# Attention with stationary values and moving, turned, normalised probabilities; q and k handed in transposed; the last expert's second product by rows

## The chip, the core and the metric

The kernel runs on one core of a Trainium2 chip. Its engines are TensorE (PE: matmuls and transposes; PEld its weight loads), VectorE (DVE), ScalarE (ACT), GpSimd (POOL) and SyncE (SP, which here only issues DMAs). Each engine works through its own list of instructions in order and waits on semaphores for the others. The metric is the device time of one execution in microseconds (us).

## What is computed

Three stages follow each other. All data are float32.

```python
# attention: 2 batches x 8 heads, 768 positions, head dimension 64
q_bits = (q @ proj > 0); k_bits = (k @ proj > 0)          # proj: 64 x 6
mask   = bucket(q_bits)[:, None] == bucket(k_bits)[None, :]
scores = where(mask, q @ k.T / 8, -1e9)
attn   = exp(scores - rowmax); attn /= rowsum(attn) + 1e-9
x      = attn @ v                                         # 1536 tokens x 512
# dense layer: w_in 512 x 2048, w_out 2048 x 512
h = x @ w_in;  x = (h * clip(h + 3, 0, 6) / 6) @ w_out
# gate: two of eight experts for each token, noisy logits, softmax of the two
# experts: w1[e] 512 x 1024, w2[e] 1024 x 512
out[mask] += weight * (relu(x[mask] @ w1[e]) @ w2[e])
```

## The kernel before, in words

**Precision.** PE multiplies float32 by splitting each operand into a high part (of type fp32r) and a low part, the rest. A product is then three: high by high, high by low, low by high. In these kernels a high part is made by a copy into a tile of type fp32r and a low part by `low_part` (L1190 to L1193), which subtracts the high part from the value.

**Units and pairs.** Two heads of one batch make a pair; there are 8 pairs, two in each of four bodies (`over_bodies`: the first and last are written out, the middle two are a loop). A unit is 128 queries of one head against its 768 keys: 12 units a pair, 96 in all. The engines run over the units in the same order, each with its own list.

**One unit.** PE computes the scores of unit n+1 (`scores`, L889): four matmuls of 384 columns, in which a mask made of hash bits is part of the contracted rows (`q_hm`, `k_lm`: 64 rows of data and 12 of bits, 76 in all; `q_hl`, `k_hh`: 128 rows). DVE clamps them out of PSUM into the tile `clamped` and keeps each row's extreme (L1245). ACT takes the exponential into `probs` (L706). PE turns `probs` with six 128x128 transposes (`probs_transpose`, L901), ACT and DVE copy one half each out of PSUM (`copy_probsT`, L674 and L1250), and PE multiplies with the turned probabilities stationary and the values moving (`attend`, L913): six matmuls of 96 columns in plain float32, which the trace records as twelve. A column of ones in `v_aug` gives the row sums. Every second unit DVE adds 1e-9, inverts and multiplies (`normalise`, L1256) into `o_nat`.

**Preparation of the next pair.** In the units between, rounds of `prep_round` (PE L874, ACT L652, DVE L1212) prepare the next pair: PE transposes q and k, ACT makes high parts, DVE low parts, PE multiplies by the projection (hashing), DVE makes bits, and POOL spreads the key bits once a pair (`k_bits_round`, L566). SP then places the rows of both heads into the operand tiles with sixteen DMAs (`place_qk`, L422). Two more rounds a pair transpose the outputs into `x0T`, the dense layer's operand.

**The dense layer** walks 48 steps in 3 groups: `up` (L978, 12 products of 512 columns), hard-swish on ACT and DVE, `down` (L990). In its first steps POOL splits the first expert's weights (`split_chunk`, L585). **The experts** take 400 tokens each: 8 chunks of hidden features, w1 then w2. The second product makes the transposed output, which is copied, transposed back on PE (`y_transpose`, L1089), scaled and added (`scale_y`) and scattered to the output by POOL (L620). The line of nearly every product in the trace is L865, that of the helper `products`; tiles tell them apart.

## Time and profile before

| | us |
|---|---|
| median of 3 runs | 988.58 (988.1 to 989.87) |
| the profiled execution, its own time | 987.08 |
| its span in the trace | 985.2 |

| engine | busy us | share of the span | instructions |
|---|---|---|---|
| PE | 894.4 | 91% | 5464 |
| DVE | 535.2 | 54% | 1057 |
| ACT | 391.5 | 40% | 623 |
| POOL | 138.7 | 14% | 113 |

The attention stage lasts to about 327 us of the span, the dense layer to about 619, the experts to the end. Shares of the whole span mix these three stages, so the rows further down are taken from single stretches. Of the chain of work that ended last, 87% is PE's. The mean granted clock of TensorE over the execution is 0.961 of full speed.

### The profile page before, as it was taken

To read this page: it belongs to the slowest core of one execution; us is meant where nothing else is said; L and a number is where in the kernel's file an instruction comes from. 1 tells how busy PE (TensorE), PEld (TensorE's weight loads), DVE (VectorE), ACT (ScalarE), POOL (GpSimd) and SP (SyncE) were. 2 spreads that over 40 slices of the span, in tenths; PEclk is the share of its full clock that TensorE was granted. 3 is DMA by queue.
4 is the path that set the end of the run, shared out by engine and by line. 5 is a ranking of instruction groups with operands and counts; after the bars stand their busy time and mean duration, and the time that the engine had idled before them with its cause. 6 is when DMAs were issued, how large, how long until landed. Compare 5 with 4: busy or idle time off the path is not lost.

```text
span 985.2 us, 15315 instructions
## 1 busy us (share of the span) xinstructions
PE 894.4 (91%) x5464; PEld 831.4 (84%) x5464; DVE 535.2 (54%) x1057; ACT 391.5 (40%) x623; POOL 138.7 (14%) x113
## 2 busy tenths in 40 slices
PE   2999999999999888999999999129999999999993
PEld 1999999999998766888888888129999999999992
DVE  2677777777766477554455444504545546545511
ACT  1455555555554333444444443103333333333310
POOL 1000000000000073000000000260124133132131
PEclk8899999999999999999999999659999999999997
DMA  8575565574550353332333230364456565465121
GB/s 182 114 192 136 146 182 140 140 182 106 138 159 27 119 191 88 104 95 77 94 99 87 85 100 17 150 227 144 148 160 207 144 191 182 142 210 167 39 66 33
DMA packets 110044, 128.40 MB, mean 130 GB/s; under 512 B 47368, under 2 KB 71944, under 8 KB 109984
## 3 DMA queue, kind: packets, MB, share of 16 engines
q1 hardware_dynamic: 93664, 94.84, 35.8%
q0 software_dynamic: 7680, 18.18, 5.6%
q10 hardware_dynamic: 8640, 14.59, 4.3%
q8 instruction: 37, 0.61, 0.3%
q14 instruction: 23, 0.19, 0.1%
HBM read 80.58 MB, written 27.40 MB: 110 GB/s over the span
## 4 chain that ended last, share of the span: by engine, by line
PE 87%; DVE 4%; DMA 2%; issue 2%; SPq 1%; POOL 1%; ACT 1%; DVEq 0%; POOLq 0%; ACTq 0%
PE banks L865 76%; PE banks L908 6%; PE banks L871 2%; PE banks L1100 1%; PE banks L1085 1%; DVE wo_l L1192 1%; SPq L413 1%; DVE wi_l L1192 1%; DMA xs<-x_sorted 1%; DMA wi_raw<-in_moe_w_in_dram 1%; POOL x_sorted L603 0%; DVE g_l L1192 0%; DMA k_nat<-in_k_dram 0%; PE banks L1012 0%; DMA k_lm<-k_bits 0%
## 5 line engine op out<-in xcount | busy, mean ns | idle before, releaser
L865 PE MATMUL banks<-v_aug,probsT 128*128 128x96 f32 x1152 | 144.4, 275 | 2.5 <-DVE probsT L1254 1.4
L865 PEld LDWEIGHTS banks<-v_aug,probsT 128*128 128x128 f32 x1152 | 137.9, 191 | 10.2 <-issue 8.0
L865 PE MATMUL banks<-xT_h,experts 128*128 128x400 f32 x512 | 144.7, 346 | 1.2 <-DVE xT_l L1192 1.2
L865 PE MATMUL banks<-hT_h,experts 128*128 128x400 f32 x512 | 137.4, 349 | 0.0
L706 ACT ACTIVATE probs<-clamped,neg_max 128x768 f32<-128x768 f32 x96 | 89.9, 936 | 110.6 <-DVE clamped L1245 110.6
L1245 DVE TENSOR_SCALAR_CACHE_REDUCE clamped<-banks 128x768 f32<-128x768 f32 x96 | 91.9, 957 | 29.7 <-PE banks L865 25.5
L1467 DVE SCALAR_TENSOR_TENSOR hT_l<-banks,hT_h 128x400 fp32r<-128x400 f32 x64 | 36.7, 574 | 129.3 <-ACT hT_h L810 129.3
L810 ACT ACTIVATE hT_h<-banks 128x400 fp32r<-128x400 f32 x64 | 32.3, 505 | 179.3 <-PE banks L865 179.3
L865 PEld LDWEIGHTS banks<-xT_h,experts 128*128 128x128 f32 x512 | 96.1, 190 | 1.6 <-DVE xT_l L1192 1.5
L865 PEld LDWEIGHTS banks<-hT_h,experts 128*128 128x128 f32 x512 | 92.9, 189 | 0.1
L865 PE MATMUL banks<-xT_l,experts 128*128 128x400 f32 x256 | 88.8, 347 | 0.0
L865 PE MATMUL banks<-hT_l,experts 128*128 128x400 f32 x256 | 88.4, 345 | 0.0
L865 PE MATMUL banks<-k_lm,q_hm 76*128 76x384 f32 x192 | 74.0, 386 | 13.9 <-DMA k_lm<-k_bits 13.9
L1309 DVE SCALAR_TENSOR_TENSOR g_f<-g_f,banks 128x512 f32<-128x512 f32 x48 | 33.0, 687 | 92.4 <-ACT g_f L744 92.3
L865 PE MATMUL banks<-x0T_h,wi_h 128*128 128x512 f32 x192 | 76.5, 399 | 4.8 <-DVE wi_l L1192 3.6
L1254 DVE COPY probsT<-banks 128x384 f32<-128x384 f32 x96 | 53.4, 557 | 48.6 <-PE banks L908 48.5
L865 PE MATMUL banks<-wo_h,g_h 128*128 128x512 f32 x192 | 76.0, 396 | 4.2 <-ACT g_h L750 4.2
L908 PE MATMUL banks<-ident,probs 128*128 128x128 f32 x576 | 78.8, 273 | 0.2 <-ACT probs L706 0.2
L1476 DVE TENSOR_TENSOR experts<-stage_all,experts 128x1024 fp32r<-128x1024 f32 x56 | 68.5, 1224 | 12.8 <-ACT experts L817 12.8
L865 PE MATMUL banks<-x0T_h,wi_l 128*128 128x512 f32 x192 | 75.5, 393 | 0.0
L865 PE MATMUL banks<-x0T_l,wi_h 128*128 128x512 f32 x192 | 75.4, 393 | 0.0
L865 PE MATMUL banks<-wo_l,g_h 128*128 128x512 f32 x192 | 75.3, 392 | 0.0
(185 smaller groups left out, 1472.4 us busy)
## 6 DMA issues: line engine op xcount, KB each, us to landing
stage_all<-in_moe_w_dram SPq DMA_DIRECT2D x56, 512.0 KB, 4.3
wi_raw<-in_moe_w_in_dram SPq DMA_DIRECT2D x48, 256.0 KB, 3.1
wo_raw<-in_moe_w_out_dram SPq DMA_DIRECT2D x48, 256.0 KB, 2.8
x_sorted<-empty_row ACTq DMA_DIRECT2D x7, 1548.0 KB, 6.8
xs<-x_sorted SPq DMA_DIRECT2D x16, 403.1 KB
k_hh<-k_pair_h SPq DMA_DIRECT2D x32, 192.0 KB
stage_all<-in_moe_w_dram SPq DMA_DIRECT2D x4, 1024.0 KB, 5.4
q_nat<-in_q_dram SPq DMA_DIRECT2D x16, 192.0 KB, 3.4
```

The source lines that it names most:

```text
L413: sp.dma_start(tiles[n][h][row:row + D, :].bitcast(FP32), part[h * D:(h + 1) * D, :].bitcast(FP32)).then_inc(aug_ready[n], 16)
L706: nc.scalar.activation(probs[g % 2], clamped[g % 2], ACT.Exp, bias=neg_max[:, g % 2:g % 2 + 1], scale=-1.0).then_inc(probs_ready, 1)
L810: nc.scalar.activation(hT_h[:, n % 2, :], banks[:, n % 2, 0:CAP], ACT.Relu).then_inc(h_high, 1)
L865: ins = mm(o, lhsT, rhs, start=first and n == 0, stop=last and n == len(pairs) - 1)
L871: last = nc.tensor.transpose(banks[:, bank, i * P:(i + 1) * P], blocks(i), ident)
L908: last = nc.tensor.transpose(banks[:, 4 + i // HC, (i % HC) * P:(i % HC + 1) * P], probs[par][:, i * P:(i + 1) * P], ident)
L1192: return nc.vector.scalar_tensor_tensor(out=low, in0=x, scalar=scale, in1=high.bitcast(FP32), op0=ALU.mult, op1=ALU.subtract)
L1245: nc.vector.tensor_scalar(clamped[par].rearrange("p (h n) -> p h n", h=2), banks[:, 2 * par:2 * par + 2, 0:HALF], MASKED, None, ALU.min, A ...
L1254: nc.vector.tensor_copy(probsT[par][:, HALF:S], banks[:, 5, 0:HALF]).then_inc(probsT_dve, 1)
L1309: nc.vector.scalar_tensor_tensor(out=g_f[i % 2], in0=g_f[i % 2], scalar=6.0, in1=banks[:, 4 + i % 2, :], op0=ALU.min, op1=ALU.mult) \
L1467: nc.vector.scalar_tensor_tensor(out=hT_l[:, n % 2, :], in0=banks[:, n % 2, 0:CAP], scalar=0.0, in1=hT_h[:, n % 2, :].bitcast(FP32), op0=A ...
L1476: nc.vector.tensor_tensor(low, piece[k % 4], high.bitcast(FP32), ALU.subtract).then_inc(piece_low, 1)
```

## The change

**Layout of the inputs.** The inputs come laid out differently (on the host, ahead of the launch): q and k of a pair with the 64 features of both heads as 128 rows and the positions as columns, v by pairs, proj padded to 128 columns for q and for k (`proj_f`, 128x2x128), the gate and noise weights in one padded array, and w_in by chunks of 128 features. PE no longer transposes q, k or the outputs.

**Preparation** moves from PE, ACT and DVE to POOL: scaling, high and low parts of q, k and v, the sum of two partial outputs (`add_o`) and the low part of `x0T`. Both hash products of a half (six matmuls) run together at the fifth and sixth step of a pair; DVE's bits come from both at once. `scores` now contracts all 128 rows, with the unused rows of `q_hm` and `k_lm` zeroed by POOL at the start.

**Attention.** ACT's exponential works in place on one of three `probs` tiles and sums the row (`den`). POOL adds 1e-9 (`add_eps`), DVE inverts, POOL multiplies the probabilities (`scale_probs`). PE turns them (`turn`), ACT makes the high part `pT_h`, DVE the low part `pT_l`, both fp32r. Three units make a run of 384 queries of one head; `attend` has the values stationary (`v_hl`: 64 columns of the high part beside 64 of the low part) and the 384 turned queries moving, four matmuls at each step, and accumulates over three steps. The upper and lower 64 rows of the result hold the high and the low values' parts; ACT copies them out and DMAs on ACT's queue (`move_o`) bring the two to the same rows, where POOL adds them.

**Last expert.** Its hidden features are all kept (`lastT_h`, `lastT_l`), and its second product runs afterwards by rows of tokens: 4 tiles of 100 tokens, 8 chunks, 3 products of 512 columns. Its output is not transposed any more.

The diff, cut to its core ("..." stands for lines left out):

```diff
@@ sync: placing @@
-            load_qk(0, 0)
...
-            load_v(0, 0)
-            load_qk(1, 1)
-            place_qk(0, 2, 6, 4, 1)
-            load_qk(2, 0)
+            sp.dma_start(proj_f, proj).then_inc(proj_loaded, 16)
+            load_all(0)
+            load(v_raw, v_in, 0, v_loaded)
+            sp.wait_ge(pads_zeroed, 1)
+            place_qk(0, 0)
+            load_all(1)
@@ gpsimd @@
+            for r in range(2):
+                for h in range(2):
+                    nc.gpsimd.memset(q_hm[r][h][D:P, :].bitcast(FP32), 0.0)
+                    last = nc.gpsimd.memset(k_lm[r][h][D:P, :].bitcast(FP32), 0.0)
...
+            def add_eps(n, i):
+                pool.wait_ge(probs_ready, n + 1)
+                at = slice(i, i + 1)
+                nc.gpsimd.tensor_scalar(den_eps[:, at], den[:, at], 1e-9, None, ALU.add).then_inc(den_ready, 1)
+
+            def scale_probs(n, i):
+                pool.wait_ge(rden_ready, n + 1)
+                nc.gpsimd.tensor_scalar(probs[i], probs[i], rden[:, i:i + 1], None, ALU.mult).then_inc(probs_scaled, 1)
...
+            for n in range(UNITS):
+                pair, c = divmod(n, STEPS)
+                add_eps(n, n % 3)
+                if pair + 1 < PAIRS:
+                    if c == 0:
+                        scale_q(pair + 1)
+                        high_q(pair + 1)
+                    if c == 1:
+                        low_q(pair + 1)
+                    if c == 2:
+                        high_k(pair + 1)
+                    if c == 3:
+                        low_k(pair + 1)
+                    if c == 5:
+                        split_v(0, pair + 1)
+                    if c == 7:
+                        spread_bits(pair + 1, n)
+                    if c == 9:
+                        split_v(1, pair + 1)
+                if pair >= 1:
+                    if c == 2:
+                        add_o(2 * pair - 2)
+                    if c == 4:
+                        low_x0(2 * pair - 2)
+                    if c == 6:
+                        add_o(2 * pair - 1)
+                    if c == 8:
+                        low_x0(2 * pair - 1)
+                scale_probs(n, n % 3)
@@ scalar @@
-                        act.wait_ge(scores_clamped, n + 1)
-                        if not is_first(m) or g >= 2:
-                            act.wait_ge(probsT_ready, 2 * n - 2)
-                        nc.scalar.activation(probs[g % 2], clamped[g % 2], ACT.Exp,
-                                             bias=neg_max[:, g % 2:g % 2 + 1], scale=-1.0).then_inc(probs_ready, 1)
-
+                        exps(n, g % 3)
+                        if copy_in(m, g):
+                            copy_o(m, g - 7)
                         if not is_first(m) or g >= 1:
-                            copy_probsT(n - 1, (g - 1) % 2, is_first(m) and g < 3)
+                            for half in range(2):
+                                high_turned(n - 1, m, g - 1, half)
+                        if copy_in(m, g):
+                            move_o(m, g - 7)
+                        if c in (3, 7) and not (is_first(m) and r == 0):
+                            high_x0(4 * m + 2 * r - (2 if c == 3 else 1))
@@ tensor @@
+            def turn(n, g, young):
+
+                pe.wait_ge(probs_scaled, n + 1)
+                for half in range(2):
+                    if not young:
+                        pe.wait_ge(turned_low, 2 * n - (1 - half))
+                    for i in range(HC):
+                        k0 = (half * HC + i) * P
+                        last = nc.tensor.transpose(banks[:, TURNED + half, i * P:(i + 1) * P],
+                                                   probs[g % 3][:, k0:k0 + P], ident)
+                    last.then_inc(turned, 1)
+
+            def attend(m, g):
...
+                for i in (2 * part, 2 * part + 1):
+                    v2 = v_hl[r][:, h, i].rearrange("p a d -> p (a d)")
+                    pairs += [(v2, pT_h[b][:, i, :]), (v2, pT_l[b][:, i, :])]
+                ins = products(banks[:, PVB, 0:HALF], pairs, part == 0, part == RUN - 1)
...
             for i in range(ETILES):
-                y_transpose(NE - 1, i)
+                rows = slice(i * TP, (i + 1) * TP)
+                for f in range(ECH):
...
+                    ins = products(banks[0:TP, 2 + i, :],
+                                   ((lastT_h[:, f, rows], high), (lastT_h[:, f, rows], low), (lastT_l[:, f, rows], high)),
+                                   f == 0, f == ECH - 1)
+                ins.then_inc(last_ready, 1)
@@ vector @@
+                        half = hash_in(m, r, c)
+                        if half is not None:
+                            hash_bits(half, next_pair(m, r, 2, half + 1), (aug_ready[r], 16 * QK_DMAS * (m + 1)),
+                                      (k_bits_ready, 2 * m + (r + 1)))
```

PE, in the middle of a pair, before: a unit's scores (`k_lm`, `q_hm` and `k_hh`, `q_hl`), a round of preparation (here transposes of k), the values (`v_aug`, `probsT`) and the turning of the probabilities (`probs` against `ident`).

```order
L865 MATMUL banks<-k_lm,q_hm 128x384 [waits scores_clamped]
L865 MATMUL banks<-k_hh,q_hl 128x384
L865 MATMUL banks<-k_lm,q_hm 128x384
L865 MATMUL banks<-k_hh,q_hl 128x384
L871 MATMUL banks<-ident,k_nat 128x128 [waits misc_dve]
L871 MATMUL banks<-ident,k_nat 128x128 x2
L865 MATMUL banks<-v_aug,probsT 128x96 [waits normalised,probsT_dve,probsT_act]
L865 MATMUL banks<-v_aug,probsT 128x96 x5
L908 MATMUL banks<-ident,probs 128x128 [waits probsT_act,probs_ready]
L908 MATMUL banks<-ident,probs 128x128 x2
L908 MATMUL banks<-ident,probs 128x128 [waits probsT_dve]
L908 MATMUL banks<-ident,probs 128x128 x2
```

PE at the same place now.

```order
L996 MATMUL banks<-k_lm,q_hm 128x384 [waits scores_clamped]
L996 MATMUL banks<-k_hh,q_hl 128x384
L996 MATMUL banks<-k_lm,q_hm 128x384
L996 MATMUL banks<-k_hh,q_hl 128x384
L1031 MATMUL banks<-ident,probs 128x128 [waits turned_low,probs_scaled]
L1031 MATMUL banks<-ident,probs 128x128 x2
L1031 MATMUL banks<-ident,probs 128x128 [waits turned_low]
L1031 MATMUL banks<-ident,probs 128x128 x2
L996 MATMUL banks<-pT_h,v_hl 128x384
L996 MATMUL banks<-pT_l,v_hl 128x384
L996 MATMUL banks<-pT_h,v_hl 128x384
L996 MATMUL banks<-pT_l,v_hl 128x384
```

The transposes of k are gone, the turning stands before the values and waits for POOL's scaled probabilities (`probs_scaled`), and the values' products wait for nothing of their own at this step.

POOL in the attention before: after its constants it has one instruction a pair.

```order
L563 IOTA token_i 128x12
L564 IOTA step_i 128x12
L570 TENSOR_TENSOR k_bits<-k_mask,big 44x768 [waits misc_dve,const_ready]
L570 TENSOR_TENSOR k_bits<-k_mask,big 44x768 [waits aug_ready0,misc_dve]
L570 TENSOR_TENSOR k_bits<-k_mask,big 44x768 [waits aug_ready1,misc_dve]
```

POOL now, in the second pair's first units, where the third pair is prepared.

```order
L629 TENSOR_SCALAR den_eps<-den 128x1 [waits probs_ready]
L582 TENSOR_SCALAR q_raw<-q_raw 128x768 [waits q_loaded]
L588 TENSOR_SCALAR q_pair_h<-q_raw 128x768 [waits aug_ready1,q_scaled]
L633 TENSOR_SCALAR probs<-probs,rden 128x768 [waits rden_ready]
L629 TENSOR_SCALAR den_eps<-den 128x1 [waits probs_ready]
L592 TENSOR_TENSOR q_pair_l<-q_raw,q_pair_h 128x768 [waits q_high]
L633 TENSOR_SCALAR probs<-probs,rden 128x768 [waits rden_ready]
L629 TENSOR_SCALAR den_eps<-den 128x1 [waits probs_ready]
L596 TENSOR_SCALAR k_pair_h<-k_raw 128x768 [waits k_loaded]
L640 TENSOR_TENSOR o_sum<-o_main,o_part 128x384 [waits o_moved,part_moved]
L633 TENSOR_SCALAR probs<-probs,rden 128x768 [waits rden_ready]
```

Each unit has its `den_eps` and its scaling on POOL, and the splitting of the next pair stands between the two.

## Rows read from the trace of the kernel before

**Rows 1.** Timeline of the start: start us, duration us, engine, line, operation, out<-in
```profile
0.79 0.20 POOL L551 MEMSET ident<- 128x128 f32 x1 [0.29 <-POOLq L1583]
...
10.58 0.68 SPq L413 DMA_DIRECT2D q_hl<-q_pair_h  x1
...
26.30 0.66 PE L865 MATMUL banks<-k_lm,q_hm 76*128 76x384 f32 x1 [13.94 <-DMA k_lm<-k_bits]
...
28.99 0.84 PE L871 MATMUL banks<-ident,q_nat 128*128 128x128 f32 x3
29.02 0.94 ACT L706 ACTIVATE probs<-clamped,neg_max 128x768 f32<-128x768 f32 x1 [18.68 <-DVE clamped L1245]
```

**Rows 2.** Timeline, PE's first products of the dense layer and of its second step
```profile
326.87 0.50 PE L865 MATMUL banks<-x0T_h,wi_h 128*128 128x512 f32 x1 [1.24 <-DVE x0T_l L1192]
...
331.33 0.39 PE L865 MATMUL banks<-x0T_h,wi_h 128*128 128x512 f32 x1
```

**Rows 3.** Window: PE, PEld, DVE, ACT, POOL busy us (count), PEclk, DMA share, GB/s
```profile
180.00:220.00 40.00, 39.84 (x319) 38.97 (x319) 28.76 (x69) 21.22 (x33) 1.46 (x1) 1.00 0.62 154
```

**Rows 4.** Timeline of one unit, PE and ACT
```profile
184.71 0.42 PE L865 MATMUL banks<-k_lm,q_hm 76*128 76x384 f32 x1
...
185.50 0.33 PE L865 MATMUL banks<-q_pair_h,proj_h 128*128 128x384 f32 x1
...
186.03 1.47 PE L865 MATMUL banks<-v_aug,probsT 128*128 128x96 f32 x12
...
187.34 0.82 PE L908 MATMUL banks<-ident,probs 128*128 128x128 f32 x6
187.86 0.48 ACT L678 COPY probsT<-banks 128x384 f32<-128x384 f32 x1
...
187.91 0.42 PE L865 MATMUL banks<-k_lm,q_hm 76*128 76x384 f32 x1
```

**Rows 5.** Timeline of DVE: a clamp, the reading of its accumulator, hash bits, a reciprocal
```profile
182.50 0.96 DVE L1245 TENSOR_SCALAR_CACHE_REDUCE clamped<-banks 128x768 f32<-128x768 f32 x1 [0.16 <-PE banks L865]
183.39 0.08 DVE L1245 DVE_READ_ACCUMULATOR clamped<-banks 128x1 f32 x1
183.39 0.60 DVE L1228 TENSOR_SCALAR q_bits<-banks,is_bit 44x384 f32<-44x384 f32 x1
...
184.60 0.17 DVE L1262 RECIPROCAL rden<-den 128x2 f32<-128x2 f32 x1
```

**Rows 6.** Groups of instructions by line and shape: busy us, mean ns, idle before
```profile
L1192 DVE SCALAR_TENSOR_TENSOR q_pair_l<-banks,q_pair_h 128x384 fp32r<-128x384 f32 x16 | 8.9, 556 | 0.7 <-PE banks L871 0.3 <-ACT q_pair_h L658 0.3
...
L570 POOL TENSOR_TENSOR k_bits<-k_mask,big 44x768 f32<-44x768 f32 x8 | 11.7, 1460 | 261.1 <-DVE k_mask L1228 261.1
```

**Rows 7.** Timeline of the dense layer's head, POOL's splitting and two operations of DVE
```profile
344.35 1.91 POOL L590 TENSOR_SCALAR experts<-stage_all 128x2048 fp32r<-128x2048 f32 x1 [69.07 <-DMA stage_all<-in_moe_w_dram]
346.34 4.62 POOL L592 TENSOR_TENSOR experts<-stage_all,experts 128x2048 fp32r<-128x2048 f32 x1
...
353.75 5.06 DVE L1192 SCALAR_TENSOR_TENSOR wo_l<-wo_raw,wo_h 128x512 fp32r<-128x512 f32 x1
...
372.43 0.67 DVE L1309 SCALAR_TENSOR_TENSOR g_f<-g_f,banks 128x512 f32<-128x512 f32 x1
```

**Rows 8.** Timeline of ACT's DMA queue, two issues in a row
```profile
44.21 1.02 ACTq L671 DMA_DIRECT2D noise_sb<-in_moe_noise_dram  x2
```

**Rows 9.** Chain of work that ended last: start us, length us, engine, tile, line, count
```profile
379.83 62.88 PE banks L865 x276
...
939.88 26.27 PE banks L865 x144
...
973.60 0.99 POOL out_dram L620
```

**Rows 10.** Windows in the dense layer's head, columns as in rows 3
```profile
355.00:360.00 5.00, 1.90 (x9) 1.23 (x7) 4.40 (x2) 0.57 (x2) 3.25 (x1) 1.00 0.04 9
360.00:365.00 5.00, 4.81 (x14) 3.85 (x15) 3.18 (x5) 2.30 (x5) 0.00 (x0) 0.66 1.02 334
...
370.00:375.00 5.00, 4.05 (x18) 3.05 (x18) 4.32 (x4) 1.87 (x4) 4.92 (x3) 1.00 0.25 68
```

More of the change, by code:

```diff
@@ new lines, in spread_bits @@
+            def spread_bits(pair, scaled=None):
+                pool.wait_ge(bits_ready, 2 * pair + 2)
+                if scaled is not None:
+                    pool.wait_ge(den_ready, scaled + 1)
+                nc.gpsimd.tensor_tensor(k_bits[KROW:BITROWS, :], bits[KROW:BITROWS, :],
+                                        big[KROW:BITROWS, :].to_broadcast([BITROWS - KROW, S]), ALU.mult) \
+                    .then_inc(k_bits_ready, 1)
+                pool.wait_ge(k_bits_ready, pair + 1)
@@ L674, in copy_probsT @@
-            def copy_probsT(n, par, young):
-                act.wait_ge(probsT_ready, 2 * n + 1)
-                if not young:
-                    act.wait_ge(pv_ready, n - 1)
-                nc.scalar.copy(probsT[par][:, 0:HALF], banks[:, 4, 0:HALF]).then_inc(probsT_act, 1)
+            act.wait_ge(proj_loaded, 16)
+            for i in range(2):
+                nc.scalar.activation(proj_h[:, i, :], proj_f[:, i, :], ACT.Copy, scale=(-1.0, 1.0)[i]) \
+                    .then_inc(proj_high, 1)
@@ new lines, in o_tiles, with copy_o @@
+            def o_tiles(m, g):
+                run, h, _ = run_of(m, g)
+                u = g // (2 * RUN)
+                return run, h, BODY // (2 * RUN) * m + u, o_main[u % 2], o_part[u % 2]
+            def copy_o(m, g):
+                run, h, u, main, _ = o_tiles(m, g)
+                act.wait_ge(pv_ready, run + 1)
+                if h == 0 and not (is_first(m) and g < 4 * RUN):
+                    act.wait_ge(o_added, u - 1)
+                if h == 1 and not (is_first(m) and g < 2 * RUN):
+                    act.wait_ge(o_moved, 32 * u)
+                nc.scalar.copy((main, o_odd)[h], banks[:, PVB, 0:HALF]).then_inc(o_copied, 1)
@@ L913, in attend @@
-            def attend(n, par, r, c, count):
-                pe.wait_ge(probsT_act, n + 1)
-                pe.wait_ge(probsT_dve, n + 1)
-                h = c % 2
-                if h == 0 and count is not None:
-                    pe.wait_ge(normalised, count)
-                last = products(banks[:, PVB, h * VN:(h + 1) * VN],
-                                [(probsT[par][:, i * P:(i + 1) * P], v_aug[r][:, h, i, :]) for i in range(SC)])
-                last.then_inc(pv_ready, 1)
-            def output_half(src, half, chunks, before):
-                pe.wait_ge(normalised, chunks)
-                pe.wait_ge(misc_dve, before)
-                transpose_half(lambda i: src[:, half * HC + i, :])
```

640 lines of the change are left out of this document (343 added, 297 removed).

## The prediction, made before the changed kernel ran

> **What bounds the kernel now.** I read the start first [rows 1]: PE has its first score at 26.30. Then the end of the attention [rows 2]: the first product of the dense layer, up(0), starts at 326.87. The attention is thus 326.87 - 26.30 = 300.6 us for 96 units (a unit is 128 queries of one head against its 768 keys), 3.13 a unit. The table of a stretch within it [rows 3] says who sets that: PE is busy 39.84 of 40 us, DVE 28.76, ACT 21.22, POOL 1.46. So PE alone bounds this stage. The timeline of one unit [rows 4] gives PE's parts, start to next start: scores 185.50 - 184.71 = 0.79; hashing (three products of 384 columns) 186.03 - 185.50 = 0.53, 0.177 each; the values 187.34 - 186.03 = 1.31 (six products, recorded as twelve); six transposes 187.91 - 187.34 = 0.57. The values are the dearest.
>
> **PE in the attention.** A unit is now scores 0.79, transposes 0.57 and four products of 384 columns, 4 x 0.177 = 0.71 [rows 4]; a pair of heads adds twelve hash products, 2.1. The transposes of q, k and the outputs are gone. A pair is 12 x 2.07 + 2.1 = 26.9 us instead of 300.6 / 8 = 37.6. If PE stayed the bound, eight pairs would save 8 x 10.7 = 85.
>
> **The other engines' sums for a pair.** DVE does a clamp (0.89 from start to next start), a reciprocal of 0.17 [rows 5] and two low parts of 0.556 [rows 6], twelve times, and twice hash bits at 0.60 [rows 5]: 12 x 2.17 + 1.2 = 27.3. ACT does an exp of 0.94 and two casts of some 0.48 [rows 4], twelve times, with copies: 12 x 1.98 + 2.9 = 26.7 before its DMA issues. POOL gets what it never did here: a scaling of 128x768 by a column in each unit, and all splitting of q, k, v. Its one-input operation took 1.91 us for 2048 elements, its two-input one 4.62 [rows 7]; by slope, 768 elements cost 0.78 (0.72 and an estimated 0.06 fixed) and 1.75, and 384 two-input elements 0.88; spreading the bits took 1.46 [rows 6]. POOL's sum is 12 x (0.12 + 0.78) + 13.7 = 24.5. No sum reaches 37.6, and any would give some 27 a pair.
>
> **A ring that none of the sums shows.** The kernel now hands each unit around: exp(n) on ACT, add_eps on POOL, reciprocal on DVE, scale_probs on POOL, transposes on PE, cast of the high part on ACT, and only behind that, in ACT's order, exp(n+2). One turn serves two units. Its price: exp 0.94 with 0.08 to read the sum out (DVE's reading of its accumulator took 0.08 [rows 5]; ACT's is not in the trace, so 0 to 0.2), add_eps 0.12 (an estimate, a column like the reciprocal's), reciprocal 0.17, scale 0.78, transposes to the first copy's start 187.86 - 187.34 = 0.52 [rows 4], two casts 0.9, and four handovers of 0.03 to 0.08, together 0.24: 3.75. Two of these turns run side by side, for even and odd units. What decides is that POOL's work for the next pair stands between add_eps(n) and scale_probs(n), so it lies inside the turn; it covers the reciprocal and its handovers (0.28), and the turn is 3.47 plus the extra work.
> Odd units (POOL's order): low_q 1.75, low_k 1.75, split_v 1.36, spread_bits 1.46 (with a handover 1.54), split_v 1.36, none: 5.22 + 5.22 + 4.83 + 5.01 + 4.83 + 3.75 = 28.9 a pair. Even units: 1.56, 1.66, three of 0.88, none: 27.0, and 0.9 for two casts of the outputs on ACT, 27.9.
> Two delays come on top. hashes(1) stands ahead of turn in PE's order at step 6 and waits for DVE's first hash bits, which stand behind low parts that wait on ACT: an estimated 1.6. And ACT issues the moves of the outputs (one, then two) and two fills: DMA issues on its queue took 1.02 us for two [rows 8], some 0.5 to 0.6 each, and what stands behind them on ACT waits; of three per round of outputs and two fills, half falls into waiting, +1.6. So 28.9 + 1.6 + 1.6 = 32 us a pair; the last pair, with no next one to split, 26. Ends: 27.3 (DVE's sum, if the ring hides in it) and 36 (POOL has one queue, so an extra of one chain can also delay the scaling of the other; the 4 us above my value are what is left if the chains do not shift apart, an estimate). I take 32, since the longest turns of the odd chain (units 1, 3) meet plain work of the even one on the other engines.
>
> **Start.** Before, q's placing began at 10.58 and the first score came at 26.30 [rows 1], 15.7 later; sixteen placing DMAs remain. Ahead of them now stand loads without PE transposes, but POOL's eight memsets of 64x768 (the 128x128 one took 0.20 [rows 1]: 0.7 each, 5.7) and four splitting operations; by the prices above q is split at about 11.7, so placing begins 1.1 later: +1.1. Ends -3 (POOL's splitting, not SP, sets it, and the memsets are cheaper) and +5 (the memsets cost the two-input rate).
>
> **Between the attention and the dense layer.** First exp 2.7 us after the first score [rows 1], seven pairs of 32 and one of 26, less 2.2 for the unit whose exp is not waited for: 247.8. From the last exp to up(0): the chain once more, the last products, copy, move, add, high and low part of the outputs; 6.6 by the prices above, 4 to 10. up(0) is at 26.30 + 1.1 + 2.7 + 247.8 + 6.6 = 284.5, against 326.87: -42.4. Its twelve products took 331.33 - 326.87 = 4.46 [rows 2] where a hot one takes 62.88 / 276 = 0.228 [rows 9], 2.73 in all: PE had been idle before; -1.7 if the waiting work moves where it starts, 0 otherwise.
>
> **Dense layer and experts.** POOL's splitting of the first expert's weights collides with DVE at the layer's head: a DVE low part with both inputs in SBUF took 5.06 while POOL worked, and one with an input in PSUM 0.67 [rows 7]. The same work meets the same work after the change, shifted: 0, between -4 and +4. In the attention every DVE input pair has one in PSUM, so I take the 0.67 kind there; the reciprocal and eps columns are tiny. PSUM banks only change numbers: 0. w_in comes in longer pieces: the load hides under the layer's products: 0, or -1.
>
> **Last expert.** Its second product now has 96 products of 512 columns at 62.88 / 276 = 0.228 instead of 96 of 400 at 26.27 / 144 = 0.182 [rows 9]: +4.4. Gone from the end: the last product ended at 939.88 + 26.27 = 966.15 and the last scatter was issued at 973.60, 7.45 later (copies, transposes, four scalings, four scatters one behind the other); now only the last tile's scaling and issue, about 1.0, stand behind it: -6.5. Net -2.1, ends -4 and +2.
>
> **Sum.** -42.4 - 1.7 - 2.1 = -46.2; the start is in the -42.4. The profiled execution was 987.08, so 940.9; the median, 988.58, is 1.5 above it: about 942.
>
> **Rivals.** (a) The ring does not bind, because the two chains overlap and the extras fall into slack. Then DVE's or PE's sum does, 27.3 to 28 a pair, 4 to 4.7 less in each of seven: 942 - 31 = 911. For it: idle time is not what the code waits on when three buffers of probabilities exist. Against: ACT's order has exp(n+2) behind the cast of n, without choice.
> (b) Slower: scale_probs takes POOL's two-input rate. Its operand is a column read by pointer and it works in place, and the trace has POOL only with constants in the one-input form. At 1.75 instead of 0.78 it adds 0.97 to each turn, 5.8 a pair, 7 x 5.8 + 5 = 46 in all: no gain, 988. If the scale and high parts are that slow too, the even chain gains another 2.9 and with it the pair 1.9 to 2: 1001. It decides from 1.75 per scaling. For it: k_bits with a broadcast operand, 44x768, took 1.46 [rows 6]. Against: 1.91 for 2048 elements [rows 7] is the form nearest to it.
> The Trainium skill (GPSIMD Engine Reference, 4.1 Engine selection) speaks against the change as a whole: it sends elementwise work on a tile to VectorE, puts two-input operations on this engine at about half VectorE's speed and one-input ones roughly at line rate. By its last clause rival (b) would not occur and the sum stays as it is; no row of this case has the form with a pointer.
> (c) Slower: the clock. PE will be busy 27 of 32 us a pair, with gaps every unit. In 355 to 360 PE was busy 1.90 of 5, and in the next 5 us its granted clock was 0.66; in 370 to 375 with 4.05 of 5 it stayed 1.00 [rows 10]. At 1.2 GHz eight score products took 28.99 - 26.30, 0.336 each, and three transposes 0.84 with their end [rows 1]; a pair on PE would be 12 x (8 x 0.336 + 6 x 0.23) + 12 x 0.336 = 53, eight of them 424 instead of 300.6: about 1105.
> The Trainium skill (TensorE: Matmul & The Clock Gate, Part 4: PE-mode transpose) states that transposes do not count as busy in the same way for the clock. By it PE's counted share would fall from 27 to 20 of 32 us, and rival (c) would be likelier than the rows alone make it; before, transposes were 0.57 of 3.13 and the clock was 1.00.
> (d) The change does not deliver: PE's work leaves, but both chains' extras are paid in full, 36 to 37.6 a pair, and the gain is spent, 970 to 988.
>
> **How the numbers follow.** Forecast, 925 to 957: 0.53. Rival (a), 905 to 925: 0.15. Heavier ring up to (d) (32 grown to 34 to 37 a pair), 957 to 985: 0.18. Slower, (b) 0.10 and (c) 0.02: 0.12. Same: 0.02. A difference of 0.2% is about what a measurement of this kernel can tell from none. 905 to 977 holds the forecast, (a) and most of the heavier ring: 0.8. Faster is 0.53 + 0.15 + 0.18 = 0.86.
>
> **What would show it.** Right: in the attention PE busy some 80 to 85%, exp(n+2) released by the cast of n, casts released by transposes, transposes by scale_probs, and odd units with low_q or low_k the longest; scale_probs near 0.78; clock 1.00; up(0) near 285; end of the last product to last scatter about 1. Wrong: scale_probs at 1.4 or more, a granted clock under 1, DVE operations of several us beside POOL, PE or DVE busy throughout (then (a)), or units of equal length whatever POOL does.

## The result, and the profile after

The changed kernel took 1087.07 us (median of 4 runs, 1080.52 to 1090.61) against 988.34 before: a ratio of 1.0991, 95% interval 1.0936 to 1.1045. It is 99 us slower, where 942 and a range of 905 to 977 had been forecast. The profiled execution took 1090.61, its span is 1088.9.

First the timeline at the two ends of the attention: the first score and the first product of the dense layer (they answer to the rows of PE in [rows 1] and [rows 2]).

```profile
27.05 0.69 PE L996 MATMUL banks<-k_lm,q_hm 128*128 128x384 f32 x1 [5.88 <-DMA k_lm<-k_bits]
...
429.75 0.63 PE L996 MATMUL banks<-x0T_h,wi_h 128*128 128x512 f32 x1
```

The start is 0.75 later than before. The attention lasts 402.7 us instead of 300.6, 50.3 a pair of heads instead of 37.6: the whole loss is there. From the first product of the dense layer to the span's end it is 1088.9 - 429.75 = 659.2, before 985.2 - 326.87 = 658.3.

The windows of the whole attention and of the stretch of [rows 3], with the same columns (PE, PEld, DVE, ACT, POOL busy us and counts, PEclk, DMA share, GB/s):

```profile
27.05:429.75 402.70, 273.54 (x1428) 240.84 (x1429) 211.85 (x496) 194.45 (x432) 346.56 (x292) 0.87 0.41 116
...
180.00:220.00 40.00, 26.32 (x136) 23.83 (x137) 21.03 (x49) 19.43 (x44) 37.18 (x31) 0.86 0.44 117
```

Before, PE was busy 39.84 of 40 us and POOL 1.46. Now POOL is busy 37.18 of 40, PE 26.32. POOL is the bound. The groups of its instructions say why (busy us, mean ns of one, idle time before it):

```profile
L633 POOL TENSOR_SCALAR probs<-probs,rden 128x768 f32<-128x768 f32 x96 | 212.5, 2213 | 8.9 <-DVE rden L1365 8.1
...
L582 POOL TENSOR_SCALAR q_raw<-q_raw 128x768 f32<-128x768 f32 x8 | 17.1, 2143 | 0.6
...
L588 POOL TENSOR_SCALAR q_pair_h<-q_raw 128x768 fp32r<-128x768 f32 x8 | 6.7, 831 | 0.7
```

Scaling the probabilities takes 2.213 us, 96 times 212.5. The prediction had 0.78. The scaling of q, by a constant, takes 2.143, so the column read by pointer is not what makes it slow. The high part of q, also one input of 128x768, takes 0.831. In the code they differ in three things: L582 and L633 work in place, write float32, and have one arithmetic operation; L588 writes another tile, in fp32r, and has two (times 1, plus 0).

The timeline of POOL from the first unit of a pair on shows no gap between its instructions beyond 0.1 us:

```profile
182.31 0.22 POOL L629 TENSOR_SCALAR den_eps<-den 128x1 f32<-128x1 f32 x1
182.61 2.14 POOL L582 TENSOR_SCALAR q_raw<-q_raw 128x768 f32<-128x768 f32 x1
184.84 0.83 POOL L588 TENSOR_SCALAR q_pair_h<-q_raw 128x768 fp32r<-128x768 f32 x1
185.65 2.20 POOL L633 TENSOR_SCALAR probs<-probs,rden 128x768 f32<-128x768 f32 x1
```

And PE waits for that scaling, in the list of waits of the attention (engine, line, what released it: us in total, times, longest):

```profile
PE banks L1031 <- POOL probs L633: 125.6, 81, 5.3
```

The theory from here: the form of one POOL instruction made the change slow. Rivals: its result's type or place and not its form; PE's granted clock, which fell from 0.99 to 0.87 over this stage; the ring of the prediction, with POOL only looking busy.

### The profile page after: what moved, and what is told of

It reads as the page before. It is cut to its first block, busy times and chain, and to the rows that moved or that the text cites. A ratio compares the mean times of both kernels' runs of the same rounds, so it can differ in the third digit from the quotient of the medians.

```text
span 1088.9 us, 13534 instructions
## 1 busy us (share of the span) xinstructions
PE 875.7 (80%) x4536; PEld 784.4 (72%) x4536; DVE 531.3 (49%) x1038; ACT 428.2 (39%) x814; POOL 492.7 (45%) x417
## 4 chain that ended last, share of the span: by engine, by line
PE 54%; POOL 28%; issue 7%; DVE 4%; ACTq 2%; ACT 2%; DMA 1%; SPq 0%; POOLq 0%; DVEq 0%
PE banks L996 51%; POOL probs L633 14%; POOL den_eps L629 2%; POOL q_raw L582 2%; POOL v_hl L612 1%; POOL k_pair_l L600 1%; POOL q_pair_l L592 1%; POOL x0T_l L645 1%; POOL o_sum L640 1%; PE banks L1217 1%; PE banks L1204 1%; POOL k_bits L621 1%; PE banks L1031 1%; DVE wo_l L1321 1%; ACTq L844 1%
## 5 line engine op out<-in xcount | busy, mean ns | idle before, releaser
L633 POOL TENSOR_SCALAR probs<-probs,rden 128x768 f32<-128x768 f32 x96 | 212.5, 2213 | 8.9 <-DVE rden L1365 8.1
L1031 PEld LDWEIGHTS banks<-ident,probs 128*128 128x128 f32 x576 | 71.3, 156 | 155.2 <-issue 76.1
L780 ACT CAST pT_h<-banks 128x384 fp32r<-128x384 f32 x192 | 84.2, 482 | 172.6 <-PE banks L1031 172.4
L725 POOL DMA_INDIRECT out_dram<-y_sb,put_at x32 | 41.3, 1291 | 203.8 <-DVE y_sb L1614 151.6
L1321 DVE SCALAR_TENSOR_TENSOR pT_l<-banks,pT_h 128x384 fp32r<-128x384 f32 x192 | 99.4, 553 | 67.6 <-ACT pT_h L780 66.5
L996 PE MATMUL banks<-hT_h,experts 128*128 128x400 f32 x448 | 120.2, 349 | 0.0
L1359 DVE TENSOR_SCALAR_CACHE_REDUCE probs<-banks 128x768 f32<-128x768 f32 x96 | 91.7, 955 | 49.2 <-PE banks L996 49.1
L771 ACT ACTIVATE probs<-probs,neg_max 128x768 f32<-128x768 f32 x96 | 90.6, 944 | 55.4 <-DVE probs L1359 37.4
L996 PE MATMUL banks<-pT_h,v_hl 128*128 128x384 f32 x192 | 81.8, 426 | 0.7 <-ACT o_main L797 0.7
L996 PE MATMUL banks<-k_lm,q_hm 128*128 128x384 f32 x192 | 75.2, 392 | 5.9 <-DMA k_lm<-k_bits 5.9
```

The source lines that it names most:

```text
L633: nc.gpsimd.tensor_scalar(probs[i], probs[i], rden[:, i:i + 1], None, ALU.mult).then_inc(probs_scaled, 1)
L725: return nc.gpsimd.indirect_dma_start(out=out, out_offset=bass.IndirectOffsetOnAxis(ap=at, axis=0), in_=src, in_offset=None, bounds_check= ...
L771: nc.scalar.activation(probs[i], probs[i], ACT.Exp, bias=neg_max[:, at], scale=-1.0, accum_out=den[:, at]).then_inc(probs_ready, 1)
L780: nc.scalar.copy(pT_h[b][:, half * HC:(half + 1) * HC, u * P:(u + 1) * P], banks[:, TURNED + half, 0:HALF].rearrange("p (c q) -> p c q", c ...
L996: ins = mm(o, lhsT, rhs, start=first and n == 0, stop=last and n == len(pairs) - 1)
L1031: last = nc.tensor.transpose(banks[:, TURNED + half, i * P:(i + 1) * P], probs[g % 3][:, k0:k0 + P], ident)
```

## The experiments

**1. The disputed cost by itself.** Eleven operations at the start of the changed kernel, `src` and `dst` float32, `flat` fp32r, `col` one column:

```diff
+            forms = [
+                lambda: nc.gpsimd.tensor_scalar(dst, src, 1.0, None, ALU.mult),
+                lambda: nc.gpsimd.tensor_scalar(dst, src, 1.0, 0.0, ALU.mult, ALU.add),
+                lambda: nc.gpsimd.tensor_scalar(src, src, 1.0, 0.0, ALU.mult, ALU.add),
+                lambda: nc.gpsimd.tensor_scalar(flat, src, 1.0, None, ALU.mult),
+                lambda: nc.gpsimd.tensor_scalar(flat, src, 1.0, 0.0, ALU.mult, ALU.add),
+                lambda: nc.gpsimd.tensor_scalar(dst, src, col, None, ALU.mult),
+                lambda: nc.gpsimd.tensor_scalar(dst, src, col, 0.0, ALU.mult, ALU.add),
+                lambda: nc.gpsimd.tensor_scalar(src, src, col, 0.0, ALU.mult, ALU.add),
+                lambda: nc.gpsimd.tensor_scalar(flat, src, col, None, ALU.mult),
+                lambda: nc.gpsimd.tensor_scalar(flat, src, col, 0.0, ALU.mult, ALU.add),
+                lambda: nc.gpsimd.tensor_tensor(dst, src, col.to_broadcast([P, S]), ALU.mult),
+            ]
```

> The changed kernel with eleven extra POOL operations of 128x768 at its start, while the other engines are nearly idle: scaling by 1 with one operation or with a second one (add 0), by a constant or by a column, in place or not, with a float32 or an fp32r result, and one product with a broadcast column. It measures the disputed cost by itself; the whole time only grows by the operations' sum. Theory A (the one-operation form is slow, 2.2 us, and the two-operation form fast, 0.83): the one-operation ones all take 2.1 to 2.2, the others 0.83, whatever their result. Theory B (the type of the result decides): all with a float32 result take 2.1 to 2.2, all with an fp32r result 0.83. Theory C (in place decides): only those in place take 2.2. Theory D (the column read by pointer decides) is already against the row of q's scaling by a constant, 2.14; by it only the column forms would be slow.

The timeline of POOL, in the order of that list:

```profile
8.98 2.16 POOL L586 TENSOR_SCALAR probs<-probs 128x768 f32<-128x768 f32 x1
11.22 0.83 POOL L587 TENSOR_SCALAR probs<-probs 128x768 f32<-128x768 f32 x1
12.13 0.83 POOL L588 TENSOR_SCALAR probs<-probs 128x768 f32<-128x768 f32 x1
13.05 2.13 POOL L589 TENSOR_SCALAR pT_h<-probs 128x768 fp32r<-128x768 f32 x1
15.26 0.83 POOL L590 TENSOR_SCALAR pT_h<-probs 128x768 fp32r<-128x768 f32 x1
16.18 2.20 POOL L591 TENSOR_SCALAR probs<-probs,rden 128x768 f32<-128x768 f32 x1
18.48 0.91 POOL L592 TENSOR_SCALAR probs<-probs,rden 128x768 f32<-128x768 f32 x1
19.48 0.91 POOL L593 TENSOR_SCALAR probs<-probs,rden 128x768 f32<-128x768 f32 x1
20.48 2.20 POOL L594 TENSOR_SCALAR pT_h<-probs,rden 128x768 fp32r<-128x768 f32 x1
22.78 0.91 POOL L595 TENSOR_SCALAR pT_h<-probs,rden 128x768 fp32r<-128x768 f32 x1
23.77 1.47 POOL L596 TENSOR_TENSOR probs<-probs,rden 128x768 f32<-128x768 f32 x1
```

Theory A holds in all ten scalings. With one operation they take 2.13 to 2.20, with the second one 0.83 (constant) or 0.91 (column), whatever the result's type and place. The column costs 0.04 to 0.08. Even the two-input product with a broadcast column, 1.47, beats the one-operation form.

**2. More forms.** Nine others in the same place: one operation (add; max), two (mult, mult; max, min), then times 1, and times 1 plus 0, on 192 and on 384 columns, and a copy.

> The changed kernel with nine more POOL operations at its start: one operation (add, or max) and two (mult and mult, or max and min) on 128x768, then one and two operations on 192 and 384 columns, and a plain copy. Theory (any form without a second operation is slow, at about 2.8 ns a column against 1.0): add and max alone 2.1 to 2.2, the pairs 0.8 to 0.9; 192 columns 0.6 against 0.25 to 0.3, 384 columns 1.1 against 0.45 to 0.5. Rival (only multiplication alone is slow): add and max alone 0.83. The copy, without any arithmetic, tells whether it is like the one or the other.

```profile
8.95 2.15 POOL L584 TENSOR_SCALAR probs<-probs 128x768 f32<-128x768 f32 x1
11.19 2.13 POOL L585 TENSOR_SCALAR probs<-probs 128x768 f32<-128x768 f32 x1
13.40 0.84 POOL L586 TENSOR_SCALAR probs<-probs 128x768 f32<-128x768 f32 x1
14.32 2.78 POOL L587 TENSOR_SCALAR probs<-probs 128x768 f32<-128x768 f32 x1
17.18 0.71 POOL L588 TENSOR_SCALAR probs<-probs 128x192 f32<-128x192 f32 x1
17.97 0.35 POOL L589 TENSOR_SCALAR probs<-probs 128x192 f32<-128x192 f32 x1
18.41 1.17 POOL L590 TENSOR_SCALAR probs<-probs 128x384 f32<-128x384 f32 x1
19.66 0.51 POOL L591 TENSOR_SCALAR probs<-probs 128x384 f32<-128x384 f32 x1
20.24 0.82 POOL L592 COPY probs<-probs 128x768 f32<-128x768 f32 x1
```

The theory was a little too wide. Any single operation is slow (add 2.15, max 2.13), but a second one is no remedy by itself: max and min take 2.78. Fast are times and plus, times and times, and the copy. From 192 to 384 columns the single form grows by 0.46 and the fast pair by 0.16, 2.4 and 0.8 ns a column. Why these pairs are fast no run here tells.

**3. The change with the fast form.** Two instructions of the changed kernel, with the same values computed:

```diff
-                nc.gpsimd.tensor_scalar(q_raw, q_raw, -SCALE, None, ALU.mult).then_inc(q_scaled, 1)
+                nc.gpsimd.tensor_scalar(q_raw, q_raw, -SCALE, 0.0, ALU.mult, ALU.add).then_inc(q_scaled, 1)
...
-                nc.gpsimd.tensor_scalar(probs[i], probs[i], rden[:, i:i + 1], None, ALU.mult).then_inc(probs_scaled, 1)
+                nc.gpsimd.tensor_scalar(probs[i], probs[i], rden[:, i:i + 1], 0.0, ALU.mult, ALU.add) \
+                    .then_inc(probs_scaled, 1)
```

> The changed kernel with a second operation (add 0) in POOL's scaling of the probabilities and of q; the values computed are the same. Theory form (the one-operation form alone made the change slow; it took 2.20 with a column and 2.13 with a constant, with the second operation 0.91 and 0.83): POOL loses 1.29 x 12 + 1.3 = 16.8 us a pair. From 50.3 a pair and the 35.0 that were left when one column was scaled at 0.29: 6 turns x 0.62 = 3.7 more than 35.0 if the whole turn counts, nothing if it hides, so 35.0 to 38.7 a pair, dense layer from 307 to 337, 970 to 1000 in all. Theory of the prediction as first priced: 32 a pair, 942. Rival clock: no more than half of the 100 us come back, 1035 or more.

Measured: 978.42, a ratio of 0.9898 to before (0.9859 to 0.9937). Two added zeros gave 109 us, and the change is now 1% faster than the kernel before. Its scaling, its attention as one window, and when the dense layer starts (321.2 is the start of its first product, 600.6 that of the last of the 192):

```profile
L633 POOL TENSOR_SCALAR probs<-probs,rden 128x768 f32<-128x768 f32 x96 | 87.2, 908 | 10.6 <-DVE rden L1366 9.9
```

```profile
26.00:321.00 295.00, 237.77 (x1428) 212.09 (x1429) 206.46 (x496) 192.01 (x432) 211.03 (x292) 0.97 0.56 158
```

```profile
L997 PE MATMUL banks<-x0T_h,wi_h x192: 387/389/796, 321.2 to 600.6; 128*128 128x512 f32 x192
```

The first score is at 25.8, so a pair takes (321.2 - 25.8) / 8 = 36.9, near the upper end of what was expected (38.7) and well above the 32 of the prediction. The granted clock is back at 0.97 with the same instructions on PE: the low clock went with the waiting for POOL. What holds 36.9 is read from POOL's timeline:

```profile
180.86 0.92 POOL L633 TENSOR_SCALAR probs<-probs,rden 128x768 f32<-128x768 f32 x1
...
181.86 0.21 POOL L629 TENSOR_SCALAR den_eps<-den 128x1 f32<-128x1 f32 x1
...
182.15 0.83 POOL L596 TENSOR_SCALAR k_pair_h<-k_raw 128x768 fp32r<-128x768 f32 x1
...
182.95 1.02 POOL L641 TENSOR_TENSOR o_sum<-o_main,o_part 128x384 f32<-128x384 f32 x1
...
183.94 0.91 POOL L633 TENSOR_SCALAR probs<-probs,rden 128x768 f32<-128x768 f32 x1
```

From scaling to scaling it is 183.94 - 180.86 = 3.08 a unit: 0.92 + 0.21 + 0.83 + 1.02 and the gaps, POOL back to back. Where units have up to 1.85 of extra work (the first four of a pair), POOL's queue is the bound, unit by unit. Over the whole attention POOL is busy only 211 of 295: elsewhere it waits, most of all for ACT's exponential, ahead of `add_eps`. The group of that instruction, and three of the waits, ahead of units 5, 7 and 11 of the same pair (counted from 0):

```profile
L629 POOL TENSOR_SCALAR den_eps<-den 128x1 f32<-128x1 f32 x96 | 20.0, 208 | 61.3 <-ACT probs L772 57.4
```

```profile
191.56 0.21 POOL L629 TENSOR_SCALAR den_eps<-den 128x1 f32<-128x1 f32 x1 [1.35 <-ACT probs L772]
...
197.44 0.21 POOL L629 TENSOR_SCALAR den_eps<-den 128x1 f32<-128x1 f32 x1 [0.83 <-ACT probs L772]
...
210.50 0.21 POOL L629 TENSOR_SCALAR den_eps<-den 128x1 f32<-128x1 f32 x1 [3.33 <-ACT probs L772]
```

Ahead of units 5 and 11, ACT's queue issues the DMAs of the outputs before that exponential (with two fills for unit 11, the issues last from 206.68 to 209.28, the exponential starts at 209.39, and DVE's clamp for it was done hardly earlier). Ahead of unit 7, PE has the hash products before the turning (193.89 to 195.05), and ACT's casts and exponential wait behind it. So POOL's queue makes the pair long in one place, and the ring's other delays in another.

**4. Almost no scaling.** POOL scales one column instead of 768, in the slow form; q's scaling stays slow.

```diff
-                nc.gpsimd.tensor_scalar(probs[i], probs[i], rden[:, i:i + 1], None, ALU.mult).then_inc(probs_scaled, 1)
+                nc.gpsimd.tensor_scalar(probs[i][:, 0:1], probs[i][:, 0:1], rden[:, i:i + 1], None, ALU.mult) \
+                    .then_inc(probs_scaled, 1)
```

> The changed kernel with POOL scaling one column of each 128x768 tile of probabilities instead of all of it (the probabilities stay unnormalised, so later stages route other tokens; the time to read is the start of the dense layer). Theory POOL (POOL's own sum bounds the attention): each unit loses 2.21 - 0.22 = 2.0 us on POOL, the sum goes from some 47 to 23 a pair, and the next limit shows: by the ring with its other prices as measured (some 3.3 plus the extra work a turn), 28 to 32 us a pair, dense layer at 255 to 290 us. Rival clock (PE's lower clock is what makes the attention long and POOL only looks busy): the dense layer starts later than 380 us.

The dense layer starts at 307.4, a pair takes (307.4 - 27.1) / 8 = 35.0, and the granted clock is 1.00 in the stretch shown and 0.97 over the attention (its 1028 us in all are not comparable, since tokens go elsewhere). So the rival of the clock falls, and POOL's scaling is worth 402.7 - 280.3 = 122 us of the attention. But 35.0 is more than the 28 to 32 expected: something else stands behind POOL's scaling, at a level hardly below 36.9. The trace shows where: POOL waits 88 us for ACT's exponential in this attention, and among the longest steps from scaling to scaling are again those to units 5, 7 and 11 (4.1, 4.0 and 4.4 us on the mean of six pairs).

```profile
L997 PE MATMUL banks<-x0T_h,wi_h x192: 387/389/797, 307.4 to 587.5; 128*128 128x512 f32 x192
```

```profile
240.00:280.00 40.00, 35.07 (x222) 31.80 (x222) 30.95 (x77) 29.37 (x68) 23.66 (x46) 1.00 0.58 166
```

**5. The extra work behind the scaling.** As experiment 3, and in the loop over the units:

```diff
                 add_eps(n, n % 3)
+                scale_probs(n, n % 3)
                 if pair + 1 < PAIRS:
...
-                scale_probs(n, n % 3)
```

> As e4_two_ops, and POOL's work for the next pair stands behind the unit's scaling instead of ahead of it. Theory ring (the extra work is inside the turn): it now falls between two scalings; each pair loses up to 7.8 of the odd chain's extras, 28 to 33 us a pair, dense layer from 250 to 295, 915 to 955 in all. Rival queue (POOL has one queue, so the extra work only delays the next unit's add_eps instead): no difference from e4_two_ops, within 5 us.

Measured: 967.89, ratio 0.9823 (0.9777 to 0.9869), 10.5 us less than experiment 3; a pair takes (309.5 - 25.7) / 8 = 35.5. Both theories were off: the queue's said within 5 us, the ring's at least 23. The list of waits (60 to 260 us) shows a wait that took part of the gain, as the next experiment supports:

```profile
DVE rden L1366 <- POOL den_eps L629: 51.1, 56, 1.3
...
POOL probs L633 <- DVE rden L1366: 24.7, 67, 1.0
```

The next unit's small add_eps now stands behind the extra work, DVE's reciprocal waits for it, and POOL then waits for the reciprocal: 24.7 us in these 200, where it was 3.7 in the same stretch of experiment 3.

**6. Without add_eps.** DVE inverts the row sum itself, and POOL's loop leaves `add_eps` out.

```diff
-                dve.wait_ge(den_ready, n + 1)
-                nc.vector.reciprocal(rden[:, i:i + 1], den_eps[:, i:i + 1]).then_inc(rden_ready, 1)
+                dve.wait_ge(probs_ready, n + 1)
+                nc.vector.reciprocal(rden[:, i:i + 1], den[:, i:i + 1]).then_inc(rden_ready, 1)
```

> As e5_behind, and DVE inverts the row sum itself, without POOL's addition of 1e-9 (a row sum is at least 1, where the addition changes no float32). Theory ring: each turn loses add_eps 0.22 and a handover of some 0.1, and the next unit's reciprocal no longer stands behind POOL's extra work: 2 to 4 us a pair less than e5_behind, 15 to 30 in all; if the queue held e5_behind at the level of e4_two_ops, the gain is larger here, 20 to 50. Rival: PE or DVE already bounds e5_behind at 28 to 30 a pair; then no difference.

Measured: 953.1, ratio 0.9627 (0.9576 to 0.9678), 14.8 us less; a pair takes (293.4 - 25.7) / 8 = 33.5. PE is at 36.0 of 40 in the known stretch and POOL at 30.7:

```profile
180.00:220.00 40.00, 36.00 (x222) 31.70 (x221) 31.50 (x78) 29.79 (x68) 30.72 (x32) 1.00 0.60 165
```

**7. The slow form put back into experiment 6.** One instruction differs.

> As e6_no_eps, but the scaling of the probabilities has its one operation again; only the form of that instruction differs. Theory (the form makes POOL's sum the bound): 12 x 1.3 = 15.6 us a pair more on POOL, its sum 25.6 + 15.6 = 41 with 1 to 4 of waits, 42 to 45 a pair instead of 33.3, dense layer from 360 to 390, 1020 to 1050 in all. Rival (with the extra work behind the scaling and add_eps gone, the slow form hides): below 985.

Measured: 1029.47, ratio 1.0399 (1.0358 to 1.044), 76 us more than experiment 6; a pair takes (368.3 - 25.7) / 8 = 42.8, inside the 42 to 45 expected. POOL is the bound again:

```profile
180.00:220.00 40.00, 27.32 (x167) 23.79 (x168) 24.01 (x59) 21.98 (x49) 37.99 (x26) 1.00 0.56 156
```

So the form decides wherever the extra work stands. Place and add_eps were worth 50.3 - 42.8 = 7.5 a pair in the slow form (less q's scaling, 1.3, which is fast here, and less what the clock gave, 0.86 there and 1.00 here).

**8. The reciprocal ahead of the clamp.** As experiment 6, and in DVE's order:

```diff
+                        invert_den(n, g % 3)
                         if not (is_last(m) and g == BODY - 1):
                             clamp(n + 1, g + 1, is_first(m) and g < 2)
-                        invert_den(n, g % 3)
```

> As e6_no_eps, and DVE inverts a unit's row sum ahead of the next unit's clamp instead of behind it. In e6_no_eps the reciprocal began 0.95 us after the row sum was there, since the clamp stood ahead. Theory ring: the scaling starts up to 0.9 earlier in each turn, 1 to 4 us a pair, 940 to 950 in all. Rival (the clamp now waits for the exponential, and the next exponential for the clamp): no gain or slower, 953 to 970.

Measured: 945.29, ratio 0.958 (0.9537 to 0.9623), the fastest version: 4.2% under the kernel before. Against experiment 6 it is 8 us by the medians, but the runs overlap (945.79 to 954.27 there, 944.15 to 951.69 here), so this last step is likely and not shown.

**9. The last expert alone.** The kernel before with only the second product of the last expert by rows.

```diff
             for i in range(ETILES):
-                y_transpose(NE - 1, i)
+                rows = slice(i * TP, (i + 1) * TP)
+                for f in range(ECH):
...
+                    ins = products(banks[0:TP, 2 + i, :],
+                                   ((lastT_h[:, f, rows], high), (lastT_h[:, f, rows], low), (lastT_l[:, f, rows], high)),
+                                   f == 0, f == ECH - 1)
```

> The kernel before with the last expert's second product by rows alone, nothing else of the change. By the prediction's own terms 4.4 us more of products and 5.8 less behind the last product (measured in the changed kernel: 1.65 from the last product's end to the last scatter's issue, 7.45 before): -1.4, to 987 or 0.9985 of before. Rival: the products of 100 rows lose more than that (some 1 to 3 us more): no change or slower, 0 to +2 us.

Measured: 986.13 against 988.48, a ratio of 0.9979 (0.9963 to 0.9996): 2.1 us less, between 0.4 and 3.7. The chain of work that ended last, here in the changed kernel, answers to [rows 9]:

```profile
481.85 64.28 PE banks L996 x276
...
1042.38 33.02 PE banks L996 x156
...
1077.05 0.99 POOL out_dram L725
```

The last scatter is issued 1077.05 - (1042.38 + 33.02) = 1.65 after the last product, before 7.45. In the profile of experiment 9 itself it is 976.01 - (941.35 + 33.02) = 1.64. There the chain from the last run of 120 products to the end of the last product takes 941.35 + 33.02 - 905.35 = 69.0, before 939.88 + 26.27 - 901.67 = 64.5: 4.5 more, where 4.4 had been forecast. The two terms thus make -1.3, within the interval.

## Why the prediction was wrong

Of the 145 us between the forecast of 942 and the measured 1087, 109 came back when the form of two instructions was mended, and 36 are left. These lie in the attention: in experiment 3 the dense layer starts at 321.2, where 284.5 had been forecast.

**The step that failed** is one term of the ring: "scale 0.78". It measured 2.21 in the changed kernel, 2.8 times as much. The price had been taken from the row of 1.91 for 2048 columns [rows 7], by the engine and the number of inputs. That row has the form times 1 plus 0, which is fast; the new instruction has a single multiplication, which is slow (experiments 1 and 2). The diff shows the difference, `1.0, 0.0, ALU.mult, ALU.add` against `None, ALU.mult`, and no POOL instruction of the kernel before had the single form. The same error sat in the scaling of q, 2.14 instead of 0.78.

**Rival (b) named the right instruction with the wrong top.** It let the scaling cost at most the two-input rate, 1.75, and gave 988 to 1001. Two things were missing. The unknown form was slower than every row that was taken as a bound. And with 2.21 it is no longer the turn that counts but POOL's whole queue: 346.6 us of busy time in 402.7. The extra 1.43 us is paid twelve times a pair, 17.2 of POOL's time, where the ring counts six turns, 8.6. (With the form mended 50.3 - 36.9 = 13.4 a pair came back, since the other limits then show.)

The Trainium skill (GPSIMD Engine Reference, 4.1 Engine selection) gives one-input operations on this engine as roughly line rate. For the copy, 0.82, and for times and plus, 0.83, the runs do not speak against it; for a single operation at 2.13 to 2.16 on the same 128x768 they do, so the rule could not exclude rival (b). Its advice to give elementwise work to VectorE did point at the engine that became the bound.

**The ring itself, 32 a pair, was too light.** With the fast form it is 36.9 (experiment 3), which is where the heavier case had been put: 957 to 985, measured 978. Even with its first term mended the forecast of 942 would have been 36 us short. The failed step is the choice between the ends, "I take 32, since the longest turns of the odd chain (units 1, 3) meet plain work of the even one". 36, the end that was set aside, came out: from a pair's first scaling to the next pair's it takes 36.0 to 36.9 in the first six pairs of experiment 3. But only a part of it comes from one queue serving two chains. By the odd chain's turns (two scalings apart, mean of six pairs):

| turn that ends with unit | 1 | 3 | 5 | 7 | 9 | 11 | sum |
|---|---|---|---|---|---|---|---|
| prediction, without its two delays | 5.22 | 5.22 | 4.83 | 5.01 | 4.83 | 3.75 | 28.9 |
| experiment 3 | 6.28 | 6.20 | 6.38 | 5.98 | 5.34 | 6.19 | 36.4 |

Units 1 and 3, where POOL works back to back, are 2.0 a pair above the prediction. Units 5, 7 and 11, with the hash products and ACT's DMA issues, are 5.0 above, where the two delays had been put at 3.2; unit 9 is 0.5 above. Smaller terms are contained in these: scaling 0.91 and not 0.78, add_eps 0.21 and not 0.12, the reading of ACT's sum 0.19 and not 0.08, two-input operations of 384 columns 1.0 and not 0.88. No run took the delays out, so this split is read from the trace and not tried.

**Right were** the mechanisms around it. PE stops being the bound, and its part was priced rightly: where nothing is waited for, a unit's turning, values and scores take 197.12 - 195.05 = 2.07 in experiment 3's profile, as forecast. (Busy time like the 36.0 of 40 in experiment 6 reads higher: products that start 0.18 apart are listed with 0.33 each, and the last one before a wait counts in full.) A wait through POOL takes its place, and there the position of the extra work and add_eps cost (experiments 5 and 6 gave 10.5 and 14.8 us). The start: +1.1 forecast, +0.75 measured, with some luck, since 1.3 of it is the slow scaling of q; in experiment 3, with the fast form, the first score came at 25.8, 0.5 earlier than before. The dense layer's head, from its first product to the long run of 276: 481.85 - 429.75 = 52.1, before 379.83 - 326.87 = 53.0 [rows 2, 9]; -1.7 had been forecast for its first twelve products, of which 1.4 came (3.02 from the first start to the thirteenth, before 4.46), and 0 for the rest, -4 to +4. The last expert: -2.1 forecast, and -2.1 by experiment 9's ratio; that the two agree so closely is luck, since the interval is 0.4 to 3.7 and 5.8 came back behind the last product where 6.5 had been put. In the changed kernel's one profile the gain does not show (659.2 against 658.3 from the dense layer's first product on); its 276 products of the dense layer alone took 64.28, before 62.88.

**Rival (c), the clock,** came in part: 0.87 on the mean in the attention, not 0.5. It did not decide: with the slow form put back into experiment 6 the clock is 1.00 and the kernel still 76 us slower, and with only the form mended (experiment 3) it is 0.97. In the changed kernel's chain of work that ended last, over the attention, PE's products have 3.2% and its turning no more, POOL's scaling 38.9%, so by this chain the low clock itself can have cost only a small part; no run took it out alone.

## What to carry to other kernels

Price a new instruction by a row of the same form: engine, number of inputs, shape, and the operations in it. If no row has that form, its cost has no upper bound from the trace, and where it stands in every unit it deserves a measurement by itself before anything else is weighed. On POOL write a scaling of such float32 tiles (192 to 768 columns were measured) as times and plus zero. And a queue that serves two chains is to be summed unit by unit: an average of 211 of 295 us hides stretches in which it never rests. DMA issues on an engine that also stands in the chain are to be counted with it.

## What the runs showed of the hardware

On 128x768 float32, plus or times as a second operation behind times made a POOL instruction 2.4 to 2.6 times faster (0.91 against 2.20, 0.83 and 0.84 against 2.13 to 2.16), while max and min took 2.78, more than max alone (2.13).

PE's granted clock did not follow its busy time alone. The windows from 60 to 260 us, first of the changed kernel and then of experiment 7 (columns as above), and PE's waits for POOL's scaling in them:

```profile
60.00:260.00 200.00, 136.52 (x707) 121.43 (x706) 104.44 (x246) 95.78 (x213) 176.02 (x149) 0.86 0.45 126
...
PE banks L1031 <- POOL probs L633: 61.8, 36, 3.8
```

```profile
60.00:260.00 200.00, 138.58 (x848) 120.60 (x849) 119.62 (x290) 113.37 (x255) 190.54 (x123) 1.00 0.54 153
...
PE banks L1030 <- POOL probs L633: 60.4, 48, 1.7
```

PE is busy for nearly the same time, 136.5 and 138.6 of 200, and waits for POOL nearly as long, 61.8 and 60.4, at 0.86 in the one and 1.00 in the other. What differs is the length of the waits, up to 3.8 us in the changed kernel and up to 1.7 in experiment 7, and the number of matmuls (707 and 848 in the records). A closer look at the changed kernel shows the clock behind one such wait:

```profile
185.00:188.00 3.00, 0.02 (x1) 0.03 (x1) 0.78 (x2) 0.10 (x1) 2.92 (x3) 0.99 0.00 0
188.00:191.00 3.00, 3.00 (x12) 3.00 (x13) 1.28 (x3) 1.78 (x3) 2.92 (x3) 0.50 0.08 20
```

PE was idle for nearly the whole of 185 to 188, and from 188 to 191 the granted clock was 0.50, the lower of its two levels (1.2 GHz), while PE was busy throughout. Which of the differences the clock follows was not tried. The Trainium skill (TensorE: Matmul & The Clock Gate, Part 4: PE-mode transpose) says that transposes do not count as busy in the same way; both kernels have the same transposes, so no run here tells that apart.

ACT's exponential with a row sum is followed by a reading of the sum, 0.194 us on the mean of 96 in the changed kernel, where DVE's reading took 0.08 [rows 5]:

```profile
L771 ACT ACTIVATION_READ_ACCUMULATOR probs<-probs,neg_max 128x1 f32 x96 | 18.7, 194 | 0.0
```
